# Opening of a fused attention and expert kernel: a new order of the first batch's steps, and Silu ahead of five exponentials

## What was changed

Six things are changed, all in the phase in which the attention work and the first chunks of the dense layers interleave.

- All ten score halves of batch 0 stand in the prologue, ahead of the first `up`; before, tile 4 was scored inside it.
- The second half of the turned probabilities of tiles 0 to 2 goes to a bank of its own (`probs_bank`).
- VectorE folds the second half of batch 0's values (`fold_first_values`); GpSimd did so before.
- ScalarE's first weight conversion (`high_weight(0)`) stands ahead of the copies of tile 1's turned probabilities, and both key folds of batch 1 ahead of VectorE's first `low_g`.
- The loads, and the first block's steps on all engines, are put in another order to match.
- In each later batch, the five exponentials of the next batch stand behind the `silu` of that step and no longer ahead of it; two key folds stand behind inversions.

The bank, and the loads:

```diff
+
+            def probs_bank(i, half):
+                return p_y[:, 2, :] if i < 3 and half == 1 else p_t[:]
...
                     if f == 0:
-                        load_weight(5)
-                        load_weight(6)
+                        load_weight(7)
+                        load_keys(2, 0)
+                        load_queries(1, 3)
+                        load_weight(8)
+                    if f == 1:
+                        load_queries(1, 4)
+                        load_weight(9)
+                        load_weight(10)
                         store_x(0)
                         store_x(1)
-                    if f == 1:
-                        load_queries(1, 3)
-                        load_weight(7)
...
                 load_queries(0, 0)
                 load_queries(0, 1)
                 load_first(1, v_v, 0, 0)
+                load_queries(0, 2)
                 load_first(2, v_v, 0, 1)
-                load_queries(0, 2)
+                load_queries(0, 3)
                 load_weight(0)
                 load_weight(1)
+                load_queries(0, 4)
                 load_first(3, k_v, 1, 0)
                 load_first(4, k_v, 1, 1)
-                load_queries(0, 3)
                 load_weight(2)
                 load_weight(3)
-                load_queries(0, 4)
+                load_queries(1, 0)
+                load_queries(1, 1)
+                load_weight(4)
+                load_weight(5)
+                load_queries(1, 2)
                 load_first(5, v_v, 1, 0)
+                load_weight(6)
                 load_first(6, v_v, 1, 1)
-                load_queries(1, 0)
-                load_keys(2, 0)
-                load_weight(4)
-                load_queries(1, 1)
-                load_queries(1, 2)
                 for b in range(NB):
                     for f in range(FA):
                         tau, p0 = third_at(b, f)
```

TensorE:

```diff
 
                 def opening(p):
 
-                    if p == 0:
-                        scores(0, 4, 0)
-                        transpose_probs(0, 3, 0)
-                    if p == 1:
-                        transpose_probs(0, 3, 1)
+                    if p in (0, 1):
+                        transpose_probs(0, 3, p)
                     if p == 2:
...
+                pe.wait_ge(qT_copied, 3)
                 transpose_probs(0, 0, 1)
                 transpose_q(0, 3)
-                scores(0, 3, 0)
                 transpose_probs(0, 1, 0)
                 transpose_probs(0, 1, 1)
+                scores(0, 3, 0)
+                scores(0, 3, 1)
+                pe.wait_ge(qT_copied, 4)
+                transpose_q(0, 4)
+                transpose_probs(0, 2, 0)
+                transpose_probs(0, 2, 1)
                 values(0, 0)
                 values(0, 1)
-                scores(0, 3, 1)
-                transpose_probs(0, 2, 0)
-                transpose_probs(0, 2, 1)
-                transpose_q(0, 4)
+                scores(0, 4, 0)
                 values(1, 0)
                 values(1, 1)
-                pe.wait_ge(shifted, 8)
+                scores(0, 4, 1)
 
                 for b in range(NB):
                     cols = slice((b % 2) * BT, (b % 2 + 1) * BT)
                         x_wait = UNITS * (2 * b + 1) if f == 0 else None
                         if b == 0:
                             pe.wait_ge(w_lo_done, 2 * f + 1)
+                            if f < 2:
+                                pe.wait_ge(shifted, 8 + f)
                             up(s, f, cols, (0, 1), x_wait)
                             opening(4 * f)
                             up(s, f, cols, (2, 3), x_wait)
```

ScalarE:

```diff
                     if t == 2:
                         if p == 0:
                             copy_pT(n, 4, 1)
-                            if more:
-                                for u in range(NT):
-                                    exp(m1, u)
+                        if p == 1 and more:
+                            for u in range(NT):
+                                exp(m1, u)
                         if p in (2, 3):
                             high_x(tau, p - 2)
                         if p == 5 and more:
...
                 exp(0, 0)
                 copy_qT(0, 2)
                 exp(0, 1)
+                exp(0, 2)
                 copy_pT(0, 0, 0)
                 copy_pT(0, 0, 1)
-                exp(0, 2)
                 copy_qT(0, 3)
+                high_weight(0)
                 copy_pT(0, 1, 0)
                 copy_pT(0, 1, 1)
+                copy_qT(0, 4)
+                copy_pT(0, 2, 0)
+                copy_pT(0, 2, 1)
                 high_x(0, 0)
                 high_x(0, 1)
-                high_weight(0)
-                exp(0, 3)
-                copy_pT(0, 2, 0)
-                copy_pT(0, 2, 1)
-                copy_qT(0, 4)
                 high_x(1, 0)
                 high_x(1, 1)
-                for i in range(1, 4):
-                    high_weight(i)
+                high_weight(1)
+                exp(0, 3)
+                exp(0, 4)
+                high_weight(2)
+                high_weight(3)
```

VectorE:

```diff
+                def fold_first_values():
+                    a = raw_first[2][:].rearrange("j h (p d) -> j h p d", d=HD)
+                    dve.wait_ge(raw_first_in[2], 16)
+                    nc.vector.tensor_tensor(a[:, :, 0:4, :], a[:, :, 0:4, :], a[:, :, 4:8, :], ALU.add).then_inc(v_first, 1)
+                    dve.wait_ge(v_first, 1)
+                    nc.vector.tensor_tensor(a[:, :, 0:2, :], a[:, :, 0:2, :], a[:, :, 2:4, :], ALU.add).then_inc(v_first, 1)
+                    dve.wait_ge(v_first, 2)
+                    nc.vector.tensor_tensor(v_sum[0][:, VH:2 * VH, :], a[:, :, 0, :], a[:, :, 1, :], ALU.add).then_inc(v_first, 1)
+
...
 
                 def opening(p):
                     if p == 0:
-                        shift(0, 4, 0)
                         fold_keys(1, 0)
-                    if p == 2:
-                        shift(0, 4, 1)
+                    if p == 1:
                         fold_keys(1, 1)
-                    if p == 4:
-                        invert(0, 4)
                     if p in (5, 6):
                         shift(1, 0, p - 5)
...
                     if t == 2:
                         if p in (2, 3):
                             low_x(tau, p - 2)
-                        if p in (0, 4) and n + 2 < BATCH:
-                            fold_keys(n + 2, p // 4)
                         if p == 1 and more:
                             invert(m1, 0)
                             invert(m1, 1)
                         if p in (2, 3, 4) and more:
                             invert(m1, p)
+                        if p in (0, 4) and n + 2 < BATCH:
+                            fold_keys(n + 2, p // 4)
                 shift(0, 1, 0)
+                shift(0, 1, 1)
                 invert(0, 0)
-                shift(0, 1, 1)
                 shift(0, 2, 0)
+                shift(0, 2, 1)
                 invert(0, 1)
-                shift(0, 2, 1)
                 invert(0, 2)
+                fold_first_values()
                 shift(0, 3, 0)
                 low_x(0, 0)
                 low_x(0, 1)
                 shift(0, 3, 1)
-                invert(0, 3)
                 low_x(1, 0)
                 low_x(1, 1)
+                shift(0, 4, 0)
+                shift(0, 4, 1)
+                invert(0, 3)
+                invert(0, 4)
```

GpSimd:

```diff
-                for half in range(2):
-                    fold_values(0, half)
+                fold_values(0, 0)
                 normalise(0, 0)
                 normalise(0, 1)
                 low_weight(0)
                 normalise(0, 2)
-                normalise(0, 3)
                 for i in range(1, 4):
                     low_weight(i)
+                normalise(0, 3)
+                normalise(0, 4)
```

More of the change, by code:

```diff
@@ L87, in raw_turn, with value_turn @@
     return 1 if n == 0 else 2 + 4 * (n - 2) + 2 * is_value + half
+def value_turn(n, half):
+    return 1 if n == 0 else 2 * n + half
 def stage_turn(i):
@@ L272, in network @@
             v_chain, v_summed = sem("v_chain"), sem("v_summed")
+            v_first = sem("v_first")
             qT_ready, qT_copied = sem("qT_ready"), sem("qT_copied")
@@ L295, in score_bank @@
             def score_bank(u):
-                return (p_s, p_h[0], p_h[1])[u % 3] if u < 8 else p_s
+                return (p_s, p_h[0], p_h[1])[u % 3] if u < 2 * NT else p_s
             def query_bank(i):
                 return p_y[:, (0, 1, 2, 0, 0)[i], :] if i < NT else p_x[:]
+            def probs_bank(i, half):
+                return p_y[:, 2, :] if i < 3 and half == 1 else p_t[:]
             def x_bank(tau, u):
@@ L331, in load_keys @@
                     else:
-                        sp.wait_ge(v_summed, 2 * n)
+                        sp.wait_ge(v_summed, value_turn(n - 1, 1))
                     sp.dma_start(raw[:], pooled(k_v, n, half)).then_inc(raw_in, 16)
```

(115 more changed lines are left out.)

## The program it belongs to

```python
# attention over pooled keys: 8 batches, 8 heads, 576 tokens, head size 64, 72 keys
k_p = k.reshape(B, H, 72, 8, D).mean(axis=3)
v_p = v.reshape(B, H, 72, 8, D).mean(axis=3)
scores = scale * np.matmul(q, k_p.transpose(0, 1, 3, 2))
scores = scores - np.max(scores, axis=-1, keepdims=True)
attn = np.exp(scores)
attn = attn / (np.sum(attn, axis=-1, keepdims=True) + 1e-09)
x = (attn @ v_p)                  # rearranged to 4608 tokens x 512
h = x @ w_in                      # 512 -> 2048
y = (h * (1.0 / (1.0 + np.exp(-h)))) @ w_out
...
# a second stage then adds to each token the output of one expert of eight, under a gate
```

## The kernel as it stood

| what | before |
|---|---|
| median of 3 runs (lowest to highest) | 1463.05 us (1462.14 to 1467.81) |
| the profiled execution's own time | 1463.51 us |
| its span in the trace | 1461.7 us |
| TensorE matmuls busy | 1356.0 us (93%) |
| VectorE busy | 728.9 us (50%) |
| ScalarE busy | 506.2 us (35%) |
| GpSimd busy | 234.8 us (16%) |
| mean granted TensorE clock, 1 is full | 0.959 |

### Profiler output for the unedited kernel

The page is one execution under the profiler, slowest core; times in us unless marked ns, Lnnn a source line. Parts: engine busy times, 40 slices in busy tenths (PEclk is TensorE's granted clock), DMA queues, the critical chain, the costliest instruction groups (busy, mean ns, idle before and its releaser), DMA issues. The chain is left out here.

```text
span 1461.7 us, 20246 instructions
## 1 busy us (share of the span) xinstructions
PE 1356.0 (93%) x7016; PEld 1164.9 (80%) x7016; DVE 728.9 (50%) x1764; ACT 506.2 (35%) x962; POOL 234.8 (16%) x213
## 2 busy tenths in 40 slices
PE   4679899999999999999999999999768999999897
PEld 3568778787787899999999999999756777777676
DVE  4464553535533122766666667666677222222743
ACT  2554444443444331221221221222356222222732
POOL 3353523414121020000000000000100000000000
PEclk7699999999999999999999999999879999999999
DMA  8436556344331257022222112221288111111721
GB/s 196 129 98 162 134 143 153 97 126 126 102 86 65 87 158 282 30 102 98 87 87 98 64 68 87 100 90 66 90 304 292 44 44 37 44 39 41 257 90 38
DMA packets 136032, 162.22 MB, mean 111 GB/s; under 512 B 45042, under 2 KB 90098, under 8 KB 135952
## 3 DMA queue, kind: packets, MB, share of 16 engines
q1 hardware_dynamic: 130832, 148.99, 33.2%
q0 software_dynamic: 5120, 12.19, 2.2%
HBM read 109.05 MB, written 56.98 MB: 114 GB/s over the span
## 5 line engine op out<-in xcount | busy, mean ns | idle before, releaser
L1144 DVE TENSOR_TENSOR g_lo<-g_full,g_hi 128x384 fp32r<-128x384 f32 x192 | 117.3, 611 | 317.2 <-ACT g_hi L1002 317.2
L719 PE MATMUL p_h<-x_hi,win_hi 128*128 128x384 f32 x768 | 270.1, 352 | 0.0
L719 PE MATMUL p_h<-x_hi,win_lo 128*128 128x384 f32 x768 | 263.9, 344 | 0.0
L719 PE MATMUL p_h<-x_lo,win_hi 128*128 128x384 f32 x768 | 263.1, 343 | 0.0
L1000 ACT ACTIVATE g_full<-p_h 128x384 f32<-128x384 f32 x192 | 94.2, 491 | 417.8 <-PE p_h L719 417.5
L748 PE MATMUL p_y<-wout_hi,g_hi 128*128 128x512 f32 x576 | 233.1, 405 | 0.0
L748 PE MATMUL p_y<-wout_hi,g_lo 128*128 128x512 f32 x576 | 227.4, 395 | 0.0
L748 PE MATMUL p_y<-wout_lo,g_hi 128*128 128x512 f32 x576 | 227.2, 394 | 0.0
L1624 PE MATMUL pe_y<-e,hT 128*128 128x512 f32 x672 | 173.6, 407 | 16.4 <-DVE hT L1709 16.4
L1242 DVE CUSTOM_DVE_ANT_0 product<-rows,w_score 128x512 f32<-128x512 f32 x297 | 186.8, 688 | 0.0
L1613 PE MATMUL pe_h<-e,exT 128*128 128x512 f32 x672 | 170.9, 403 | 2.0 <-DVE exT L1696 2.0
(11 more groups left out here) (157 smaller groups left out, 1441.6 us busy)
## 6 DMA issues: line engine op xcount, KB each, us to landing
e_raw<-in_moe_w SPq DMA_DIRECT2D x64, 512.0 KB, 5.4
xT_hi<-x_hi SPq DMA_DIRECT2D x24, 384.0 KB, 2.7
xT_lo<-x_lo SPq DMA_DIRECT2D x24, 384.0 KB, 3.9
y_half<-y_sb SPq DMA_DIRECT2D x12, 768.0 KB, 3.7
x_hi<-xT_hi SPq DMA_DIRECT2D x12, 768.0 KB, 6.2
x_lo<-xT_lo SPq DMA_DIRECT2D x12, 768.0 KB, 7.8
rows<-y_half SPq DMA_DIRECT2D x12, 768.0 KB, 4.6
out<-rows SPq DMA_DIRECT2D x12, 768.0 KB, 4.1
```

The source lines that it names most:

```text
L719: last = nc.tensor.matmul(p_h[s % 2][:, 0:BT], win[pw][:, slot, ch * P:(ch + 1) * P], x[px][:, ch, cols], start=ch == 0 and i == 0, stop=c ...
L1144: nc.vector.tensor_tensor(g[s % G_RING][1][:], g_full[s % 2][:], g[s % G_RING][0][:].bitcast(F32), ALU.subtract).then_inc(g_lo_done, 1)
```

## A guess before measuring

TensorE was taken to bound the kernel nearly everywhere, leaving only its idle places in the attention phase to win. The recurring stall's 25 us plus the opening's 10 us made 35 us: 1428 us, range 1411 to 1447 us.

## On the chip

Run time went down by 2.7%.

The kernel became faster. The median is 1425.17 us against 1463.84 us for the kernel before in the same comparison, 38.7 us less; the ratio is 0.9725, with a 95% interval of 0.9696 to 0.9754. One of the four executions of the kernel after ran in a slow state of the chip (1898.33 us, at a granted clock of 0.652) and is left out of the ratio; the other three took 1422.19 to 1425.32 us.

What follows compares the result with a forecast made beforehand.

Steps and rivals of the forecast that it cites:

- The recurring stall: Second values half waiting for the first half's low part in six batches, 21.1 us in all; Silu first saves 25 us.
- 17 us of wait: Part of TensorE's 21.1 us wait for the low part, in six batches, that Silu ahead of the exponentials should remove.
- slow matmuls: Matmuls after each of six waits, 0.52 us instead of 0.34; estimated at 1.5 us per event, 8 us taken off.
- The opening: Start of the kernel: earlier first `up` and less waiting for batch 1's keys, minus new waits; together 10 us.
- The first dense matmul: First `up` in the opening, at 47.93 us before; expected some 7 us earlier.
- the new waits: In the opening, waits for tiles 3 and 4, expected to give perhaps 4 us back.
- the reason given for the late start: In the opening, GpSimd sits 12.22 us behind the first weight, delaying tile 2's normalising and so the first `up`.
- The strongest way to no gain: Exponentials still precede the high part, six waits stay 21.1 us, opening starts late: 1468 us; within 0.5% given 0.08.
- The value fold on VectorE: In the opening, an estimated 2.3 us on VectorE, helping start dense work a few microseconds late in the no-gain case.

## Afterwards

### Why the prediction came out right

The prediction was 1428 us, and 1425.17 us was measured. The main cause was the one it named first: in six batches five exponentials stood ahead of a Silu on ScalarE, and TensorE waited 21.1 us in all, ahead of its second values half, for a low part of x that VectorE could not take in time: VectorE's list stood still for that Silu, with two inversions still to do ahead of the low part. With those exponentials moved behind the Silu and nothing else changed, the kernel took 1428.98 us against 1464.34 us, 35.4 us less; with everything else changed and the exponentials left where they were, it took 1457.52 us, 6.8 us less.

The recurring stall was priced at 25 us, 17 us of wait and 8 us of slow matmuls. The mechanism was as described: the inversions (of the sums of the exponentials, on VectorE) now run while the exponentials do, and the low part comes almost as TensorE wants it. The size was too small. The wait fell to 0.8 us, so 20.3 us went instead of 17. And the slow matmuls were put at 1.5 us an event, read from the first event, where the matmuls were back at 0.34 us within one `up` (the twelve matmuls of the dense layers that come next). With the exponentials alone moved, the first two events gave back 1.6 and 1.7 us beyond their waits, as estimated, but each of the other four gave 2.8 us. In the fifth, all twelve matmuls of that `up` took 4.01 us together where they take 2.20 us after.

The prediction left open whether ScalarE's list or VectorE's makes TensorE wait. Both are needed for most of it. A run that left the Silu late and only moved two inversions behind the low part on VectorE took 24.0 us off, and cut the wait from 21.1 to 5.7 us; the run that moved the exponentials on ScalarE and left VectorE's order alone ended the wait. The 5.7 us of wait are what is left where the Silu is late and the inversions are out of the way.

The opening was priced at 10 us; alone it gave 6.8 us. Here two errors met. The first dense matmul was to come 7 us earlier and came 14.6 us earlier (33.31 instead of 47.93 us). But the new waits were put at 4 us, and one alone, for the normalised probabilities of tile 3 behind three weight conversions on GpSimd, took 6.87 us; by step 8 of the dense work the lead had fallen from 15.5 us (step 2) to 8.2 us. The step that failed is the reason given for the late start, that GpSimd's 12.22 us behind the first weight hold up the first `up`. That is GpSimd's idle time: TensorE waited only 2.30 us for this normalising in the kernel before. With that conversion moved alone, GpSimd normalised tile 2 at 31.50 instead of 40.24 us, the first dense matmul came only 2.4 us earlier, and the kernel took 1462.95 us. TensorE's own list stood in between. Which other moves of the opening brought the rest of the 14.6 us stays open; the full clock in this stretch is one part, for which the prediction had no term.

That the total came out within 3 us owes something to luck: the stall alone gave 10 us more than its price, the opening alone 3 us less, and the two together 3.5 us less than their sum, a difference no larger than the noise of the three times.

The strongest way to no gain, that the exponentials still stand ahead of the high part of x, which ScalarE takes, is true of the order and harmless: in the fifth event the high part starts at 361.87 us, as the last exponential ends, and TensorE takes the second values half at 363.67 us without an idle row before it. The value fold on VectorE, put at 2.3 us there, took 4.1 us (1.17, 1.64 and 1.25 us), but the dense work did not start late.

In the six events nothing was saved in switches of ScalarE's function between exponential and Silu: with the exponentials alone moved, ScalarE loads a table 20 times in the first 640 us, as before, at 1.28 us each. (The whole change has 18, and the two fewer lie in the opening.) The Trainium skill, in "ScalarE activation tables: per-element evaluation and per-set limits", section "What a function is on this engine", gives 1283 ns between functions of different sets; the mean of these loads agrees. The gain of the six events is in what the loads and the exponentials stand in front of, not in their number.

### What to carry to other kernels

When an engine waits for a small last step, walk the list of the engine that does this step upward: the instruction at its head may wait for something unrelated, and hold up work whose inputs have long been there. Move what is ready and awaited ahead of bulk work that is not yet needed, on the engine whose list blocks; here one such move was worth 35 us and a rebuilt prologue 7 us. Price a stall of a matmul engine with the slow matmuls that follow it, from more than one event.

### What the runs showed of the hardware

Not every idle time of TensorE slows what follows. In the fifth event of the kernel before, after 3.40 us of idle time, one 128x384 matmul started every 0.32 us and took 0.52 us, at a granted clock of 0.50, for a whole `up` of twelve; at full clock one starts every 0.17 us and takes 0.33 us. In the second event, after 3.41 us, the clock read 1.00 for another 1.4 us of work before it fell to half. With two inversions moved behind the low part, the fifth event had 0.85 us of idle time and the first 1.48 us, and the matmuls behind both ran at a granted clock of 1.00 at once. So taking 2.5 us off the wait gave back the slow matmuls too.

The column of the granted clock can read full where the matmuls are slow. From 20 to 50 us it read 0.51 in the kernel before, and 1.00 in the run with the exponentials alone moved, which has the same prologue. The matmuls there were equally slow in both: the first dense ones took 0.52 us each. A matmul's own duration is the safer witness.

VectorE's key fold of 72 x 256 took 0.42 us in the median of 13 and 3.27 us once, beside three GpSimd instructions that ran back to back; this is what TensorE waits for at 86.02 us. The timeline of the kernel after:

```profile
82.10 1.05 POOL L1444 TENSOR_TENSOR v_sum<-raw_first 72x256 f32<-72x256 f32 x1
82.61 3.27 DVE L1130 TENSOR_TENSOR k_sum<-raw 72x256 f32<-72x256 f32 x1
83.12 1.25 POOL L1459 TENSOR_TENSOR win_lo<-w_raw,win_hi 128x512 fp32r<-128x512 f32 x1
84.34 1.25 POOL L1459 TENSOR_TENSOR wout_lo<-w_raw,wout_hi 128x512 fp32r<-128x512 f32 x1
```

The fold starts during the first of them and ends 0.29 us after the last. The Trainium skill, in "SBUF — State Buffer", section "Who interferes with whom", says that VectorE and GpSimd share a pair of ports under an exclusive lock; the rows fit that, but no run here took GpSimd's work away to show it.
